# Attention products in four column tiles of 32 tokens, with TensorE's work in another order

## What was changed

Near scores are computed as four diagonal blocks of 32 x 32 instead of two of 64 x 64: the rest of a 64-block is written by the scores at distance 32 or masked. Output sums and spans keep their columns, but each product of 64 output rows becomes two of 32. TensorE's list in the loop is reordered so that column-tiled products stand together: scores of the first half in one run before the second transposes, then phases, then outputs, near scores, spans and scores of the second half in one run, then the transposes of y and both state additions. VectorE takes the angle before the state's first step and the mask before the other chunk's first step. ScalarE copies the logits after the decays and the transposed rows before it changes to the sine table.

```diff
+TILE = 32
 def sum_spans(g, u, hf):
-                    for r in (0, IM):
-                        mm = nc.tensor.matmul(bank[r:r + IM, hl * NSPAN:(hl + 1) * NSPAN], log_all[:, at:at + IM],
+                    for r in range(0, P, TILE):
+                        cols = slice(at + r % IM, at + r % IM + TILE)
+                        mm = nc.tensor.matmul(bank[r:r + TILE, hl * NSPAN:(hl + 1) * NSPAN], log_all[:, cols],
                                               spans[:], start=True, stop=True, tile_position=(0, r))
 def gram_near(g, hf):
-                    for j in range(0, P, C):
-                        ts = slice(j, j + C)
-                        mm = nc.tensor.matmul(ps_s[ts, h * C:h * C + C], kd[:, h, ts], qd[:, h, ts],
+                    for j in range(0, P, TILE):
+                        ts = slice(j, j + TILE)
+                        at = h * C + j % C
+                        mm = nc.tensor.matmul(ps_s[ts, at:at + TILE], kd[:, h, ts], qd[:, h, ts],
                                               start=True, stop=True, tile_position=(0, j))
 def sum_y(g, u):
-                    for j in range(NJ):
-                        ts = slice(C * j, C * j + C)
-                        nc.tensor.matmul(ps_y[ts, hs], qs[:, u, h, ts], state[:, u, j, h, :], start=(h == 0),
-                                         stop=False, tile_position=(0, C * j), skip_group_check=True)
+                    for r in range(0, P, TILE):
+                        ts = slice(r, r + TILE)
+                        nc.tensor.matmul(ps_y[ts, hs], qs[:, u, h, ts], state[:, u, r // C, h, :], start=(h == 0),
+                                         stop=False, tile_position=(0, r), skip_group_check=True)
...
-                    for j in range(NJ):
-                        ts = slice(C * j, C * j + C)
-                        mm = nc.tensor.matmul(ps_y[ts, hs], scores[:, h, :], vv[:, u, h, j, :],
-                                              start=False, stop=(h == H - 1), tile_position=(0, C * j),
-                                              skip_group_check=True)
+                    for r in range(0, P, TILE):
+                        mm = nc.tensor.matmul(ps_y[r:r + TILE, hs], scores[:, h, r % C:r % C + TILE],
+                                              vv[:, u, h, r // C, :], start=False, stop=(h == H - 1),
+                                              tile_position=(0, r), skip_group_check=True)
 # TensorE's list, one turn of the loop
-                if mid:
-                    turn(mid[0], 0)
-                if late:
-                    sum_logits(back_one(pe, late[0]))
-                if pre:
-                    sum_mids(*pre, m1)
-                    sum_ends(*pre)
-                if mid:
-                    gram_near(mid[0], 0)
-                    gram8(mid[0], 0)
-                    gram16(mid[0], 0)
-                    turn(mid[0], 1)
-                    gram32(mid[0], 0)
-                if late and u == 0:
-                    sum_y(*late)
+                turn(mid[0], 0)
+                pe.wait_ge(s["xt_copied"], after("xt_copied", back_one(pe, late[0])))
+                sum_mids(*pre, m1)
+                sum_ends(*pre)
+                sum_logits(back_one(pe, late[0]))
+                gram_near(mid[0], 0)
+                gram8(mid[0], 0)
+                gram16(mid[0], 0)
+                gram32(mid[0], 0)
+                turn(mid[0], 1)
                 if m2 is not None:
                     sum_phase(m2, u, pre)
-                if late and u != 0:
-                    sum_y(*late)
-                if mid:
-                    gram_near(mid[0], 1)
-                if pre:
-                    pe.wait_ge(s["decays_made"], after("decays_made", pre[0]))
-                    sum_spans(*pre, 0)
-                if mid:
-                    gram8(mid[0], 1)
-                    add_to_state(*mid, 0)
-                if pre:
-                    if u is not None:
-                        pe.wait_ge(s["reduced"], after("reduced", m2, u + 1))
-                    else:
-                        pe.wait_ge(s["ends_made"], after("ends_made", pre[0]))
-                    sum_spans(*pre, 1)
-                if mid:
-                    add_to_state(*mid, 1)
-                if late:
-                    turn_y(*late, pre)
-                if mid:
-                    gram16(mid[0], 1)
-                    gram32(mid[0], 1)
+                sum_y(*late)
+                gram_near(mid[0], 1)
+                pe.wait_ge(s["decays_made"], after("decays_made", pre[0]))
+                sum_spans(*pre, 0)
+                gram8(mid[0], 1)
+                gram16(mid[0], 1)
+                gram32(mid[0], 1)
+                if u is not None:
+                    pe.wait_ge(s["reduced"], after("reduced", m2, u + 1))
+                else:
+                    pe.wait_ge(s["ends_made"], after("ends_made", pre[0]))
+                sum_spans(*pre, 1)
+                turn_y(*late, pre)
+                add_to_state(*mid, 0)
+                add_to_state(*mid, 1)
 # VectorE's list
+                if u == 0:
+                    angle(m2)
                 if late and late[1] == 0:
                     first_step(*late)
-                if u == 0:
-                    angle(m2)
...
-                if mid and mid[1] == 1:
-                    first_step(*mid)
...
-                if mid:
-                    mask(mid[0])
+                mask(mid[0])
+                if mid[1] == 1:
+                    first_step(*mid)
 # ScalarE's list
                 if late[1] == 0:
-                    copy_logits(back_one(act, late[0]))
                     cosines(m1)
...
-                if pre:
-                    decays(*pre)
-                if late[1] == 1:
-                    copy_logits(back_one(act, late[0]))
+                decays(*pre)
+                copy_logits(back_one(act, late[0]))
...
-                    span_decays(*pre, 1)
+                span_decays(*pre, 1)
+                act.wait_ge(s["x_turned"], after("x_turned", late[0]))
+                nc.scalar.copy(xt[:], ps_e0[:, 0:HD].rearrange("p (n t) -> p n t", n=3)
+                               ).then_inc(s["xt_copied"], 1)
                 if u == 1:
                     to_trig()
                     sines(m2)
-                if late:
-                    act.wait_ge(s["x_turned"], after("x_turned", late[0]))
-                    nc.scalar.copy(xt[:], ps_e0[:, 0:HD].rearrange("p (n t) -> p n t", n=3)
-                                   ).then_inc(s["xt_copied"], 1)
```

More of the change, by code:

```diff
@@ L783, in body @@
                 u, m1, m2, m3, m4, parity, other, it = prep
-                if mid:
-                    copy_turned(mid[0], 0)
+                copy_turned(mid[0], 0)
                 if late[1] == 0:
-                    copy_logits(back_one(act, late[0]))
                     cosines(m1)
@@ L981, in sum_values @@
                     hs = slice(h * D, h * D + D)
[L982 to L986, removed]
+                    for r in range(0, P, TILE):
+                        mm = nc.tensor.matmul(bank[r:r + TILE, hs], scores[:, h, r % C:r % C + TILE],
+                                              vv[:, u, h, r // C, :], start=(h == first), stop=(h == last),
+                                              tile_position=(0, r), skip_group_check=True)
                 return mm
@@ L992, in sum_queries @@
                     hs = slice(h * D, h * D + D)
[L993 to L996, removed]
+                    for r in range(0, P, TILE):
+                        ts = slice(r, r + TILE)
+                        mm = nc.tensor.matmul(bank[ts, hs], qs[:, u, h, ts], state[:, u, r // C, h, :],
+                                              start=(h == first), stop=(h == last), tile_position=(0, r),
+                                              skip_group_check=True)
                 return mm
@@ L1104, in finish @@
                 gram16(g, 0)
+                gram32(g, 0)
                 turn(g, 1)
-                gram32(g, 0)
                 sum_queries(g - 1, 0, ps_y, range(H), last=H - 1).then_inc(s["y_summed"], 1)
```

## The program it belongs to

```python
# attention: B, H, S, D = 4, 8, 768, 48; a = a_re + i a_im, its size held under 0.999
for t in range(S):
    S_re, S_im = a[t] * (S_re + i S_im)            # per row of the state (D x D)
    S_re += outer(k[t], v[t])
    y[t] = q[t] @ S_re
# x = y as 3072 rows of 384; each of 8 experts takes 384 rows (greedy by gate logit)
x[rows] = relu(x[rows] @ w1[e]) @ w2[e]            # 384 -> 1024 -> 384
out = ((x @ w_a) * (x @ w_b)) @ w_out              # 384 -> 1536 -> 384
```

## Baseline

| | before |
|---|---|
| median of 3 runs | 1127.0 us (1123.74 to 1127.07) |
| span of the profiled execution | 1127.5 us |
| TensorE matmul busy | 1067.2 us (95%) |
| VectorE busy | 811.5 us (72%) |
| ScalarE busy | 507.4 us (45%) |
| GpSimd busy | 445.2 us (39%) |

### Its profile

The page is one execution under the profiler, slowest core; times in us unless marked ns, Lnnn a source line. Parts: engine busy times, 40 slices in busy tenths (PEclk is TensorE's granted clock), DMA queues, the critical chain, the costliest instruction groups (busy, mean ns, idle before and its releaser), DMA issues.

```text
span 1127.5 us, 36418 instructions
## 1 busy us (share of the span) xinstructions
PE 1067.2 (95%) x14142; PEld 980.1 (87%) x14142; DVE 811.5 (72%) x1807; ACT 507.4 (45%) x955; POOL 445.2 (39%) x473
## 2 busy tenths in 40 slices
PE   4799999999999928899999999999999999999998
PEld 2588888888887817899999999999999999999998
DVE  6879999999998888856865865865864864874222
ACT  7767777777776333224324324313323323323422
POOL 6556665656566327613303403403403402502501
PEclk9989999999999958999999999999999999999999
DMA  6434334444443153030030030030030030030000
GB/s 134 80 65 87 80 79 90 91 91 91 91 91 79 39 168 133 29 129 6 21 120 12 21 114 18 21 112 21 21 112 21 21 112 21 14 119 21 15 8 22
DMA packets 163610, 73.74 MB, mean 65 GB/s; under 512 B 140016, under 2 KB 158192, under 8 KB 163568
## 3 DMA queue, kind: packets, MB, share of 16 engines
q1 hardware_dynamic: 160496, 63.73, 21.7%
q0 software_dynamic: 3072, 9.44, 2.6%
HBM read 63.71 MB, written 9.44 MB: 65 GB/s over the span
## 4 chain that ended last, share of the span: by engine, by line
PE 89%; DVE 5%; issue 2%; DMA 2%; ACT 1%; SPq 0%; POOL 0%; DVEq 0%; ACTq 0%; POOLq 0%
PE tb L2271 27%; PE acc L1887 7%; PE acc L1889 7%; PE acc L1888 7%; PE ps_t L864 4%; PE ps_u L908 4%; PE ps_s L934 2%; PE ps_s L923 2%; PE tb L1887 2%; PE tb L1889 2%; PE tb L1888 2%; PE ps_y L967 2%; PE ps_y L973 2%; PE ps_r L897 2%; PE ps_s L955 1%
## 5 line engine op out<-in xcount | busy, mean ns | idle before, releaser
L2082 ACT CAST ab_high<-ab 128x384 fp32r<-128x384 f32 x95 | 48.8, 514 | 222.4 <-DVE ab L2167 206.3
L2167 DVE TENSOR_TENSOR ab<-tb,a_sb 128x384 f32<-128x384 f32 x95 | 52.9, 557 | 97.4 <-PE tb L2271 92.0
L1935 POOL TENSOR_TENSOR w_low<-w1s,w_high 128x384 fp32r<-128x384 f32 x64 | 65.7, 1036 | 144.2 <-ACT w_high L2020 144.2
L1860 POOL DMA_INDIRECT xg<-x_rows,tok_next x24 | 25.0, 1040 | 211.9 <-issue 209.2
L2271 PE MATMUL tb<-x_high,wb_high 128*128 128x384 f32 x288 | 99.6, 346 | 0.0
L1887 PE MATMUL acc<-wo_high,ab_high 128*128 128x384 f32 x288 | 98.1, 341 | 0.1
L2271 PE MATMUL tb<-x_high,wa_high 128*128 128x384 f32 x288 | 97.4, 338 | 0.0
L1889 PE MATMUL acc<-wo_high,ab_low 128*128 128x384 f32 x288 | 97.4, 338 | 0.0
L1888 PE MATMUL acc<-wo_low,ab_high 128*128 128x384 f32 x288 | 97.0, 337 | 0.0
L2072 ACT COPY a_sb<-tb 128x384 f32<-128x384 f32 x96 | 46.1, 480 | 112.8 <-PE tb L2271 112.8
L2271 PE MATMUL tb<-x_high,wb_low 128*128 128x384 f32 x288 | 96.6, 335 | 0.0
(11 more groups left out here) (382 smaller groups left out, 3025.1 us busy)
## 6 DMA issues: line engine op xcount, KB each, us to landing
w1s<-in_moe_w SPq DMA_DIRECT2D x8, 1536.0 KB
w2s<-in_moe_w SPq DMA_DIRECT2D x8, 1152.0 KB, 9.4
a_re_in<-in_a_re SPq DMA_DIRECT2D x30, 192.0 KB, 3.2
a_im_in<-in_a_im SPq DMA_DIRECT2D x30, 192.0 KB, 3.7
qk<-in_q SPq DMA_DIRECT2D x24, 192.0 KB, 2.8
qk<-in_k SPq DMA_DIRECT2D x24, 192.0 KB, 3.3
vv<-in_v SPq DMA_DIRECT2D x48, 96.0 KB, 3.0
x_rows<-ysb SPq DMA_DIRECT2D x24, 192.0 KB, 3.0
```

Of the source, the lines that this page charges most:

```text
L1935: nc.gpsimd.tensor_tensor(w1p[1][:, f % NW1, :, :], w1_tile(f), w1p[0][:, f % NW1, :, :].bitcast(F32), ALU.subtract).then_inc(s["w1_low"], 1)
L2082: nc.scalar.copy(abp[0][:, f % 2, :], ab[:, f % 2, :]).then_inc(s["ab_high"], 1)
L2167: nc.vector.tensor_tensor(ab[:, f % 2, :], tb[(2 * f + 1) % 4][:, 0:CAP], a_sb[:, f % 2, :], ALU.mult).then_inc(s["ab_made"], 1)
```

## On the chip

Slower: a run takes 12.5% more time than it did.

The kernel became slower: 1266.43 us (median of 4 runs, 1261.09 to 1274.67) against 1126.03 us (4 runs), a ratio of 1.125 (95% interval 1.121 to 1.130). It is 140 us slower, where a gain of 5.5 us was forecast.

What follows compares the result with a forecast made beforehand. TensorE carries the chain and would need some 1.5 us less per chunk, but nearly full VectorE caps the gain; 4 to 5 us in the loop plus about 1 us at start and finish give 1127 - 5.5 = 1121.5 us, range 1113 to 1130.

Steps and rivals of the forecast that it cites:

- layout change: TensorE's span products: up to 0.18 us estimated per layout change; eight fewer per chunk give up to 1.4 us.
- the doubled instructions: TensorE's value sum: its instructions double, so its 0.93 us may shrink a little or not at all.
- the value sum: On TensorE, 0.93 us before; may shrink a little or not at all.
- VectorE leaves little room: Attention loop: VectorE idles 1.69 us per 30 us stretch, so the gain's ceiling is about 19 us over 11 stretches.
- 4 to 5 us in the loop: Expected gain in the attention loop, counted as 0.4 us in each of some eleven stretches.
- 1 us at its ends: Expected gain of about 1 us from the kernel's start and finish.
- waits that go: Waits in the attention loop expected to vanish, among them the mask's 0.21 us; gain counted at 0.4 us per stretch.
- The mask's wait: VectorE's mask waits 0.21 us for the last scores; this wait was expected to go.
- a half of the near scores: On TensorE, 0.48 us before; with half the columns it may fall to about 0.3 us.
- The strongest way to the other side: State additions after phase rounding delay VectorE's state step: 0.3 us in 22 chunks, 6.6 us, 1134 us; slower overall 0.15.

## Review

### Why the prediction was wrong

**The main cause.** The kernel takes 140 us more because one turn of TensorE's loop grew from 1641 to 2154 instructions (as the traces record them) and is then brought in again in every turn. Before, no instruction packet falls into 85 to 350 us, nearly the whole loop; after, two turns (179.64 to 262.61 us) hold 20, of 16 KB each (packets, MB, share of the DMA engines):

```profile
q8 instruction: 20, 0.33, 1.8%
```

TensorE runs out of instructions while they come. From 100 to 300 us it stops 21 times for more than 1 us. In 20 of these stops an instruction packet comes to its end, and TensorE goes on 1.2 to 1.6 us later. The stops fall on the same instructions in every turn: five times out of five the near scores of a half break off with 9 of their 32 instructions to go. TensorE's waits in the kernel after, 100 to 300 us, are mostly for its own issue, on spans (ps_r and ps_e L880), scores at distance 16 (L942), near scores (L920) and transposes (L859); the numbers are us in total, times, longest us:

```profile
PE ps_r L880 <- issue: 14.5, 5, 3.4
PE ps_s L942 <- issue: 14.1, 5, 3.4
PE ps_e L880 <- issue: 9.2, 5, 2.1
PE ps_s L920 <- issue: 8.5, 5, 2.0
PE ps_t L859 <- issue: 3.7, 4, 1.5
```

Before, in the same stretch, this was all:

```profile
PE ps_t L864 <- issue: 1.7, 7, 0.3
```

So the stops are 50.0 us in 200 us, against 1.7 us. Two turns of the loop, before and after:

```profile
core 0: us, PE busy (x) PEld busy (x) DVE busy (x) ACT busy (x) POOL busy (x), PEclk, DMA share, GB/s
189.44:248.75 59.31, 58.84 (x1611) 48.42 (x1610) 55.38 (x79) 45.17 (x79) 36.42 (x34) 1.00 0.40 86
220.42:304.96 84.54, 62.31 (x2122) 53.35 (x2121) 54.88 (x78) 45.08 (x78) 34.88 (x34) 0.86 0.30 65
```

A turn takes 42.3 us where it took 29.7 us; the stops are about 50.0 x 42.3 / 200 = 10.6 us of the 12.6 us, and TensorE's busy time grew by 1.7 us a turn. The loop has ten turns, so it accounts for some 126 us of the 140 us; the rest lies in the peeled chunks, the start and the finish, which weren't tried apart.

That this is the cause was shown by lengthening the loop and nothing else: with the order and the tiles of before, and one group of scores computed twice, the loop has 2153 instructions, 20 packets fall into two turns, and the kernel took 1328.1 us, where the added work alone gives 1154 us. With the new order and the products of before, 1642 instructions in a turn, no packets fall into the loop and the kernel took 1120.56 us.

The Trainium skill, in "Runtime: NRT & Kernel Launch", section "Instruction fetch mechanics", states that TensorE's instruction memory is a queue of 128 KiB, 2048 instructions, refilled in blocks of 16 KiB, and that a taken branch whose target lies outside the current window of two pages forces a fetch. The traces agree on the blocks (16 KB a packet) and on 1641 against 2154 instructions. They don't bear out the window of two pages, since the loop of 1641 instructions branched back without a packet. Whether the bound of 2048 holds stays open: a loop of 1770 recorded instructions was fetched again too, but it brought 9 packets a turn, more than the 8 blocks that 128 KiB hold (an estimate from the Trainium skill's figures). On the cost they differ: the Trainium skill calls a crossing mostly hidden, and here it stopped TensorE for up to 3.4 us at a time.

**The clock is a consequence, as far as these runs show.** In the kernel after, the granted clock was 0.84 over 100 to 300 us, and the state's additions took 359 ns each (120 to 260 us) where they took 270 ns. But with the loop's length unchanged, the new order kept 1.00, and in every kernel with a long loop, with narrow tiles or without, it fell (0.83 to 0.91). What the lower clock costs wasn't measured by itself. The kernel of before with one group of scores computed twice gives an idea: its stops took 10.5 us of a turn, and TensorE's busy time grew by 6.4 us a turn beyond the added products, at a granted clock of 0.85 against 1.00.

**The step that failed.** The prediction summed TensorE's work by product and by layout change, and said of the doubled instructions only that the value sum might then shrink little or not at all. It took for granted that instructions are always there, so what 512 more of them cost in a turn of the loop stood at nothing, without a reason. That term measured some 12.6 us in each turn, 10.6 us of it stops, and its sign is the other way.

**What held, and what was luck.** The prediction held that VectorE leaves little room, and forecast 4 to 5 us in the loop and 1 us at its ends, 5.5 us in all, from waits that go. The new order alone, with tiles of 64, took 1120.56 us, 6.0 us less than before (ratio 0.993 to 0.997). That VectorE caps the gain is borne out: TensorE's busy time fell by 1.4 us a turn (58.84 to 56.10 us in two turns), the turn by 0.6 us, and TensorE now waits for VectorE for 6.8 us in 200 us, where it didn't before. That the size fits is luck in good part. The forecast counted the narrow tiles in, and it looked for the gain in VectorE's waits. The mask's wait did go (0.8 us in two turns), but another came, and VectorE's idle time fell by only 0.2 us in two turns; its busy time fell by 1.1 us (the new order alone, columns as above):

```profile
183.34:241.37 58.03, 56.10 (x1610) 48.21 (x1609) 54.32 (x79) 44.96 (x78) 35.00 (x34) 1.00 0.41 88
```

Two of its steps on the state became shorter (1208 to 920 ns and 768 to 540 ns each), two others longer (1246 to 1517 ns and 952 to 1250 ns); why wasn't tried. The value sum did better than forecast, 0.68 us for 0.93 us. That a half of the near scores falls from 0.48 us to about 0.3 us came near: in the changed kernel 29 of its 32 instructions ran in 0.28 us, and with the output sums in tiles of 64 all 32 took 0.39 us:

```profile
229.35 0.28 PE ps_s L920 x29
```

**The strongest way to the other side** was named as the state additions that come after the phase rounding, with 0.3 us in each chunk. It was the wrong mechanism: with the new order alone VectorE's state step waits for these additions for 0.4 us once in two chunks, and the kernel was still faster than before. In the changed kernel it waits 5 to 7 us for them, once in two chunks; the runs suggest that this comes from TensorE's stops ahead of them, since it isn't there without them.

**What wasn't reached.** Whether narrow tiles in a loop that stays with the engine would beat 1120.56 us isn't known: the shortest loop with them that was run, 1770 instructions, was already fetched again.

### What to carry to other kernels

Before splitting products into more and narrower ones inside a loop, count the instructions of one turn on that engine, as the trace counts them (a weight load and a multiply for each pass), and compare with loops of the same engine that are known not to be fetched again; here 1642 was safe and 1770 was not. In a profile, "issue" stops in the middle of a run of products without semaphores, together with more packets in the instruction queue, are the sign. The share of issue in the chain is no sign by itself: with the new order alone it was 6%, against 2% before, without a stop over 1 us or a packet in those turns.

### What the runs showed of the hardware

The loss begins with a step: 128 more instructions in a turn (1642 to 1770) cost 81 us (1120.56 to 1201.73 us), the next 128 cost 7 us, and the 256 after that 58 us. Each long loop brought 9 to 10 packets in every turn (72 in eight turns with 1770 or 1898 instructions, 80 with 2154). By the block of 256 instructions that the Trainium skill gives in "Runtime: NRT & Kernel Launch", section "Instruction fetch mechanics", a whole turn of 1770 to 2154 instructions would be 6.9 to 8.4 blocks, an estimate; the packets are those of a whole turn and some two more. The number of instructions doesn't set the loss alone: with 2153 or 2154 in a turn the kernel took 1264.93, 1266.43 and 1328.1 us, depending on which they were and in which order. In the changed kernel an instruction packet took 0.9 to 1.4 us from its start to its end.
